# The attention part of a mixer kernel: operands packed by the host, inner products in column halves, scores a chunk ahead, one batch after the other

## The edit

- The host packs the inputs: `qk` holds q and k of a chunk already with the head dimension on the partitions, `kv` holds k and v with the tokens on the partitions (so k is loaded twice), each 512 KB a chunk in 4 KB rows. Tokens of k and v lie in reverse order in a chunk. The transposes of q and k and the four copies that served them are gone.
- The product inside a chunk is turned round: V is now the stationary operand (64 columns), the decayed scores are the moving one (128 columns), and the two heads of a pair write to PSUM partitions 0 to 63 and 64 to 127. The output is thereby `x` with the dimension on the partitions, as the router wants it; four transposes bring it back to tokens for `keep`.
- Scores are made one chunk ahead, in two pairs of PSUM banks.
- The batches run one after the other, unrolled. The first chunk of a batch has no term from the state, the last makes no update.
- The decay table is no longer made by matmuls: DVE makes the powers in all partitions (`pw`), and eight DMAs of 64 KB, four from SP and four from ACT, read one partition of it (0 for the even heads, 64 for the odd ones) 128 times, each time one element on.
- The copy `xT` goes from DVE to ACT; the high parts of the first expert's weights go from POOL to ACT.

```diff
@@ shared
+        def decay_rows(eng, a, pair):
+            at = a * DH * HP * 2 * P + pair * 2 * P
+            powers = bass.AP(pw.tensor, at, [[HP * 2 * P, 1], [1, P], [1, P]])
+            eng.dma_start(decay[:, a, pair, :], powers).then_inc(s["decay_in"], 16)
@@ SP
-            load_qk(0, 0)
-            load_q(1, 0)
-            sp.wait_ge(s["tables_in"], 64)
...
+            load_qk(0)
+            load_kv(0)
+            sp.wait_ge(s["powers_done"], 1)
+            for pair in range(HP):
+                decay_rows(sp, 0, pair)
+            for t in range(1, RING):
+                load_qk(t)
+                load_kv(t)
...
+            for t in range(RING, NT):
+                sp.wait_ge(s["scores_ps"], 2 * (t - RING) + 2)
...
+                load_qk(t)
+                sp.wait_ge(s["o_ps"], t - RING + 1)
+                sp.wait_ge(s["kdec_done"], nth_update(t - RING) + hands_on(t - RING))
+                load_kv(t)
+                if t - 2 < CH:
+                    load_first(t - 2)
@@ POOL
+            pool.wait_ge(s["decay_in"], 128)
...
+            for t in range(2, NT):
+                if hands_on(t):
+                    decayed_k(t)
+                if t - 3 in range(CH):
+                    first_low(t - 3)
@@ ACT
+            for t in range(NT):
+                xT_copy(t)
+                if t > 0:
+                    keep_copy(t - 1)
+                if t - 2 in range(CH):
+                    first_high(t - 2)
+            keep_copy(NT - 1)
@@ DVE
+            for t in range(NT):
+                if t + 1 < NT:
+                    decayed_scores(t + 1)
+                if hands_on(t):
+                    if has_state(t):
+                        old_state(t)
+                    new_state(t)
+                if t + 1 < NT and has_state(t + 1):
+                    scale_q(t + 1)
+                if t > 0:
+                    logits_copy(t - 1)
+            logits_copy(NT - 1)
@@ PE
-                    for h in range(H):
-                        pe.matmul(psO[:, h * DH:(h + 1) * DH], lhsT=AT[b][:, h % 2, h // 2, :], rhs=v_sb[u][:, h * DH:(h + 1) * DH],
-                                  start=(h == 0), stop=False, skip_group_check=True)
+            def within_chunk(t):
+                pe.wait_ge(kv_in[t % RING], 16 * (t // RING) + 16)
+                pe.wait_ge(s["AT_done"], 2 * t + 2)
+                if t >= 1:
+                    pe.wait_ge(s["xT_done"], t)
+                for pair in range(HP):
+                    for a in range(2):
+                        h = 2 * pair + a
+                        mm = pe.matmul(psO[DH * a:DH * (a + 1), pair * P:(pair + 1) * P], lhsT=kv_sb[t % RING][:, 1, h * DH:(h + 1) * DH],
+                                       rhs=AT[t % 2][:, a, pair, :], start=(pair == 0), stop=not has_state(t), skip_group_check=True)
...
+            scores(0)
+            keep_warm(24)
+            pe.wait_ge(s["wg_in"], 16)
+            for t in range(NT):
+                if t + 1 < NT:
+                    scores(t + 1)
+                if hands_on(t):
+                    update(t)
+                within_chunk(t)
+                if has_state(t):
+                    from_state(t)
+                if t > 0:
+                    x_logits(t - 1)
+                    x_transposes(t - 1)
+            x_logits(NT - 1)
+            x_transposes(NT - 1)
```

More of the change, by code:

```diff
@@ L34, with mixer_kernel @@
 P = 128
[L37 to L40, removed]
+def mixer_kernel(nc, qk, kv, lam2, w_gl, w1, w2, mu, w_k, w_v, w_r, out):
+    B, S, D = out.shape
+    DH = 64
+    H = D // DH
+    E = w1.shape[0]
     F = w1.shape[2]
@@ L112, in mixer_kernel @@
         a_bufs = lay(PART1, RAW,
[L113 to L121, removed]
+                     *[(f"qk_sb{i}", [P, 2, HP, P]) for i in range(RING)], *[(f"kv_sb{i}", [P, 2, D]) for i in range(RING)],
+                     *[(f"{n}{i}", [P, HP, P]) for n in ("qsT", "state", "xT") for i in range(2)],
+                     *[(f"kdec{i}", [P, D]) for i in range(2)], *[(f"AT{i}", [P, 2, HP, P]) for i in range(2)],
+                     ("dstate", [P, HP, P]), ("decay", [P, 2, HP, P]))
+        qk_sb, kv_sb = a_bufs[0:RING], a_bufs[RING:2 * RING]
+        qsT, state, xT, kdec, AT = (a_bufs[2 * RING + 2 * i:2 * RING + 2 * i + 2] for i in range(5))
+        dstate, decay = a_bufs[-2:]
         (x_tok,) = lay(KEEP, TEMP, ("x_tok", [P, XW]))
@@ L151, in mixer_kernel @@
         omu_sb = sb("omu_sb", [P, 2, KD])
[L152 to L153 removed]
+        lam_sb = sb("lam_sb", [P, HP])
         logits = sb("logits", [P, NT, E + 1])
@@ L306, in load_early @@
[L306 to L319, removed]
@@ L326, in raw_free @@
+            for k in range(CH):
+                sp.wait_ge(s["part_p"], k + 1)
+                (load_w2 if k % 2 else load_w1)(1, k // 2, s["raw_in"])
             def raw_free(r, c):
@@ new lines, in new_state @@
+            def new_state(t):
+                u = nth_update(t)
+                dve.wait_ge(s["update_ps"], u + 1)
+                if t >= 1:
+                    dve.wait_ge(s["o_ps"], t)
+                for a in range(2):
+                    r = slice(DH * a, DH * (a + 1))
+                    out_block, added = state[u % 2][r, :, r], by(psU[:, :], HP)[r, :, r]
+                    if has_state(t):
+                        ins = dve.tensor_tensor(out_block, added, dstate[r, :, r], ALU.add)
+                    else:
+                        ins = dve.tensor_copy(out_block, added)
+                ins.then_inc(s["state_done"], 1)
@@ new lines, in update @@
+            def update(t):
+                u = nth_update(t)
+                pe.wait_ge(s["kdec_done"], u + 1)
+                pe.wait_ge(kv_in[t % RING], 16 * (t // RING) + 16)
+                if u >= 1:
+                    pe.wait_ge(s["state_done"], u)
+                for pair in range(HP):
+                    c = slice(pair * P, (pair + 1) * P)
+                    mm = pe.matmul(psU[:, c], lhsT=kdec[u % 2][:, c], rhs=kv_sb[t % RING][:, 1, c], start=True, stop=True)
+                mm.then_inc(s["update_ps"], 1)
@@ L961, in x_logits, with from_state @@
+            def from_state(t):
+                u = nth_update(t - 1)
+                pe.wait_ge(s["qs_done"], FIRST + u + 1)
+                pe.wait_ge(s["state_done"], u + 1)
+                for pair in range(HP):
+                    mm = pe.matmul(psO[:, pair * P:(pair + 1) * P], lhsT=state[u % 2][:, pair, :], rhs=qsT[t % 2][:, pair, :],
+                                   start=False, stop=True, skip_group_check=True)
+                mm.then_inc(s["o_ps"], 1)
             def x_logits(t):
-                pe.wait_ge(s["xT_done"], FIRST + t + 1)
+                pe.wait_ge(s["xT_done"], t + 1)
@@ L1194 @@
     arrays, args = {}, []
-    for name in _INS:
-        a = _np.ascontiguousarray(inputs[name])
+    for name, a in _packed(inputs).items():
         arrays[f"in_{name}_dram"] = a
```

343 lines of the change are left out of this document (142 added, 201 removed).

## The computation

```python
Dmask = np.where(rel >= 0, lam[:, None, None] ** rel[None, :, :], 0.0)
lam_pow = lam[:, None, None] ** (pos[None, :, None] + 1)
for b in range(nb):
    qb, kb, vb = (q[:, :, sl], k[:, :, sl], v[:, :, sl])
    intra = np.einsum('bhic,bhjc->bhij', qb, kb) * Dmask[None]
    intra = np.einsum('bhij,bhjd->bhid', intra, vb)
    inter = np.einsum('bhid,bhde->bhie', qb * lam_pow[None], kv_state)
    out[:, :, sl] = intra + inter
    rev_pow = lam[:, None, None] ** (block - 1 - pos[None, :, None])
    kv_state = lam_block[None, :, None, None] * kv_state + np.einsum('bhsd,bhse->bhde', kb * rev_pow[None], vb)
```

## Baseline

| | us |
|---|---|
| device time, median of 3 runs | 533.63 |
| lowest and highest | 531.44, 534.05 |
| profiled execution, first to last instruction | 531.6 |
| PE busy | 498.8 (94%) |
| DVE busy | 286.4 (54%) |
| ACT busy | 198.7 (37%) |
| POOL busy | 159.9 (30%) |

### Profiler output for the unedited kernel

One profiled execution on the slowest core, in us unless ns is written; L12 is line 12 of the kernel. 1 busy time (PEld: TensorE's weight loads), 2 busy tenths in 40 slices (PEclk: granted clock), 3 DMA queues, 4 the chain that ended last, 5 costly groups with the idle time before them and its releaser, 6 DMA issues.

```text
span 531.6 us, 8613 instructions
## 1 busy us (share of the span) xinstructions
PE 498.8 (94%) x2895; PEld 432.4 (81%) x2896; DVE 286.4 (54%) x481; ACT 198.7 (37%) x335; POOL 159.9 (30%) x120
## 2 busy tenths in 40 slices
PE   7899999998689999999999999659999999999997
PEld 7799999896568787877787878539889989988985
DVE  2557777683556564746574747357435444534511
ACT  1322332204226262626262626236525534544410
POOL 1137666244523534343434444371000000000000
PEclk9999999999799999999999999958999999999999
DMA  5999975124474757574758561052000001001001
GB/s 120 176 299 274 231 190 156 40 84 165 153 237 148 248 161 237 164 250 131 244 164 307 182 234 40 20 163 75 1 31 30 1 20 39 0 20 39 0 21 39
DMA packets 66181, 68.27 MB, mean 128 GB/s; under 512 B 44008, under 2 KB 45552, under 8 KB 66160
## 3 DMA queue, kind: packets, MB, share of 16 engines
q1 hardware_dynamic: 56752, 51.91, 33.5%
q0 software_dynamic: 3360, 11.07, 6.6%
q10 hardware_dynamic: 6048, 5.01, 2.9%
HBM read 56.94 MB, written 11.05 MB: 128 GB/s over the span
## 4 chain that ended last, share of the span: by engine, by line
PE 71%; DVE 8%; issue 6%; ACT 4%; DMA 4%; POOL 3%; ACTq 2%; POOLq 1%; DVEq 0%; SPq 0%
PE bank L1035 17%; PE bank L1037 16%; PE bank L1036 16%; PE bank L1003 4%; DVE wl L809 4%; ACT wh L523 3%; PE bank L950 3%; PE bank L984 2%; PE bank L1058 2%; PE bank L1007 2%; PE bank L997 2%; PE bank L965 2%; POOL xs_dram L419 2%; PE bank L1044 1%; DVE y_sb L824 1%
## 5 line engine op out<-in xcount | busy, mean ns | idle before, releaser
L809 DVE TENSOR_TENSOR wl<-raw,wh 128x1024 fp32r<-128x1024 f32 x48 | 81.1, 1730 | 1.0
L384 POOL TENSOR_TENSOR wl<-raw,wh 128x1024 fp32r<-128x1024 f32 (+1 forms) x24 | 70.1, 2922 | 2.7 <-POOL wh L382 1.4
L1035 PE MATMUL bank<-wh,hh 128*128 128x512 f32 x128 | 53.5, 418 | 3.4 <-DVE hl L803 2.1
L803 DVE TENSOR_TENSOR hl<-bank,hh 128x512 fp32r<-128x512 f32 x32 | 22.1, 689 | 63.3 <-ACT hh L519 63.2
L1035 PE MATMUL bank<-wh,xh 128*128 128x512 f32 x128 | 51.7, 404 | 1.5 <-DVE xl L841 1.5
L514 ACT ACTIVATE h_sb<-bank 128x512 f32<-128x512 f32 x32 | 19.1, 596 | 90.9 <-PE bank L1037 58.3
L1037 PE MATMUL bank<-wh,hl 128*128 128x512 f32 x128 | 50.9, 397 | 0.0
L1036 PE MATMUL bank<-wl,hh 128*128 128x512 f32 x128 | 50.6, 395 | 0.0
L1037 PE MATMUL bank<-wh,xl 128*128 128x512 f32 x128 | 50.4, 394 | 0.0
L1036 PE MATMUL bank<-wl,xh 128*128 128x512 f32 x128 | 50.0, 391 | 0.0
L523 ACT ACTIVATE wh<-raw 128x1024 fp32r<-128x1024 f32 x48 | 48.9, 1053 | 0.0
(11 more groups left out here) (175 smaller groups left out, 1012.4 us busy)
## 6 DMA issues: line engine op xcount, KB each, us to landing
raw<-in_moe_w_dram SPq DMA_DIRECT2D x64, 512.0 KB, 4.8
x_tok<-xs_dram POOLq DMA_DIRECT2D x16, 258.0 KB, 4.3
ys_dram<-y_sb ACTq DMA_DIRECT2D x16, 256.0 KB, 2.9
q_sb<-in_q_dram SPq DMA_DIRECT2D x13, 256.0 KB, 4.8
k_sb<-in_k_dram SPq DMA_DIRECT2D x13, 256.0 KB, 5.1
v_sb<-in_v_dram SPq DMA_DIRECT2D x12, 256.0 KB, 5.4
out_dram<-o_sb SPq DMA_DIRECT2D x12, 256.0 KB, 2.0
raw<-in_moe_w_k_dram SPq DMA_DIRECT2D x4, 512.0 KB, 4.5
```

What stands on the lines that cost most here:

```text
L384: pool.tensor_tensor(out=parts[i][1][:, bass.ds(c, 1), :], in0=w, in1=parts[i][0][:, bass.ds(c, 1), :].bitcast(F32), op=ALU.subtract).then ...
L803: dve.tensor_tensor(hl[:, 4 * g:4 * g + 4, :], by(psT[g][:, :], 4), hh[:, 4 * g:4 * g + 4, :].bitcast(F32), ALU.subtract).then_inc(s["hl_d ...
L809: dve.tensor_tensor(parts[1 - p][1][:, c, :], raw[:, c, :], parts[1 - p][0][:, c, :].bitcast(F32), ALU.subtract).then_inc(s["part_l"], 1)
L1035: pe.matmul(ps, lhsT=a_high, rhs=b_high, start=start, stop=False)
```

## Timing with the edit

The kernel now needs 3.6% less time.

| | before | changed |
|---|---|---|
| median, us | 533.36 (4 runs) | 514.56 (4 runs) |
| lowest and highest | 531.44, 534.05 | 513.64, 515.82 |
| profiled execution, first to last instruction | 531.6 | 512.1 |

The ratio is 0.964, with a 95% interval of 0.962 to 0.967: 18.8 us less. The profiled execution's own device time is 513.64, 1.5 above its span. The forecast was 510.4 with a range of 502 to 522.

The account below looks back on a forecast made before the run. PE was taken to bound attention. Start 18.4, clock 2.0, loop 57.0, then 0.8 and 0.5 put the router's first step at 78.7, 24.0 earlier; 531.6 - 24.0 + 0.8 = 508.4, plus 2.0 gives 510.4 us, range 502 to 522.

Parts of the forecast that it names:

- the likeliest case: Whole kernel: the forecast itself, 510.4 us, with its own range 507 to 514 and a chance of 42 in 100.
- PE bounds the stage, and goes on bounding it: Twelve attention chunks: PE sets the time before and after; a full chunk falls from 6.91 to 5.25 us.
- W: PE's product inside a chunk, 16 passes: 1.09 us if column halves run side by side, 1.76 if not; 1.73 before.
- The loop: Attention from the second chunk's scores to the last in-loop output transposes: PE's pieces sum to 57.0 us, 83.1 before.
- The start: Before the loop: decay table landed at 16.7 us, second chunk's q and k behind it, its scores at 18.4.
- The clock: PE idle from 10.3 to 18.4 us at the start drops its clock to half: 2.0 us lost.
- The tail: After the last chunk: dummy transposes wait for the last `keep` copy, so `codeT` comes 0.8 us later.
- The rest carried over: From the router's first step to the end: nothing changed, 428.9 us carried over as before.
- the halves take turns: Rival, product inside the chunk: column halves run one after the other, +8.0 us, 518.4; chance 14 in 100.
- The table lands fast: Rival, start: second chunk's scores from 13.0 us and no clock loss, -5.4 - 2.0, so 503.0; chance 17 in 100.
- DVE, POOL or the loads last: Rival, attention chunks: these bound the chunk instead of PE, likelier 3 to 8 us more, about 516; chance 22 in 100.
- Slower: Rival, start: eight table transfers served one after another, landing at 43.3, +26.7 us, 537.1; chance 3 in 100.

Follow-up runs that it names:

- the late update: PE's state update moved behind the product from the state, instead of between scores and product inside the chunk, against the changed kernel: 513.5 us.

## Afterwards

### Why the prediction was right, and where it was off

The time fell as forecast, by 18.8 us where 23.2 were forecast; 514.6 is inside the range, and just above the likeliest case's own 507 to 514. It was partly luck: three errors that made the time longer (together 5.3) were partly offset by others that made it shorter. Point by point:

- **PE bounds the stage, and goes on bounding it**: right. PE was busy 53.77 of 53.77 us in the loop's middle, and PE work put back came back one for one.
- **W, the product inside the chunk**: forecast 1.09, measured 1.02. The halves overlap (1.51 in turns). The rule of the Trainium skill ("TensorE: Matmul & The Clock Gate", The mechanism), that weight loads on the same row group do not overlap with products, would have left it near 1.73. The trace does not agree: the loads of this piece, 136 ns each, started 109 ns apart on each half while earlier products were in flight, and did so in turns as well. The Trainium skill's page "TensorEngine Tiling (Array Packing)" (When to Use Tiling) names this very change, the swap of the two operands with column tiling, and by its Theoretical Speedup it gives up to twofold; measured were 1.73 / 1.02 = 1.7.
- **The loop**: forecast 57.0, measured 62.2, of which 1.8 are the half clock. Of the other 3.4, the step that failed was that I took the update and the product from the state at their old rows and put the changes of mode (between the whole array and its row or column halves) wholly inside the scores' 1.09. Leaving a half-array mode costs up to 0.20 us on the piece behind: the update 10 x 0.20 = 2.0, and the product from the state 10 x 0.14 = 1.4 (it has 1.09 too, but its old row of 0.95 already held 0.06 over the update's 0.89), and 0.2 on one logits piece. The output transposes, now behind the logits, add 11 x 0.05 = 0.5, and W takes off 12 x 0.07: 3.3 together. The row that says so was in my hands: eight transposes behind the scores at 1.02, four behind other work at 0.44. The Trainium skill says it in words ("TensorEngine Tiling (Array Packing)", Key Properties): changing the tiling mode drains the engine; it gives no price.
- **The start**: forecast 16.7 for the table and 18.4 for the second scores, measured 19.7 and 20.05, so 1.7 late. The table's 3.0 were partly offset by luck: I let the load come 1.8 behind the table, and it came only 0.2 behind it, since both were under way together. For the table the cause was named and is shown: from eight partitions it came at 14.5. By the Trainium skill ("SBUF — State Buffer", Door 1) the table would have been 2 us later than my count, at 18.7; I should have had 2.6, since its 11.6, an estimate, stand in the place of my 9.0, and thus 19.3. The trace agrees better with that than with my own row: 19.7. Measured, half a megabyte out of two partitions took from about 7 to 19.7, the time for issue and completion included: 0.26 MB / 12.7 us = 21 GB/s each, somewhat below the 27 a port of the Trainium skill. That these transfers also hold up their own queue, for up to 2.4 us an issue on SP and 3.8 on ACT, I had not priced. It is not shown that the narrow source is the reason: from eight partitions single issues still took up to 2.4, though the four of SP together took 4.7 in place of 5.7.
- **The clock**: forecast 2.0 lost, measured 0.99 + 0.82 = 1.8 in the two pieces, and 1.7 in the kernel that keeps PE busy.
- **The tail**: forecast +0.8, measured +1.0; the stretch from the last loop transposes to the router's first step 1.1 for 1.3.
- **The rest carried over**: forecast as before, measured 1.2 us shorter from `codeT` to the end (425.3 for 426.5). The difference goes with the clock: before, it was still at half when the mixer's first products ran, here it came back about when they began. The stretch of the first products (columns as above), before:

```profile
358.60:362.00 3.40, 3.40 (x13) 3.40 (x12) 3.28 (x7) 2.75 (x6) 2.39 (x3) 0.50 0.71 198
```

and after:

```profile
340.90:345.00 4.10, 4.10 (x25) 4.10 (x24) 3.92 (x8) 3.34 (x8) 2.52 (x3) 0.96 0.71 204
```

The same by the chain of waits, where the first thirteen products before took 0.32 each, and all but the first here 0.17 to 0.18; before:

```profile
358.96 0.32 PE bank L1035
```

and after:

```profile
341.51 0.17 PE bank L1026
```

All 14 profiled executions fall into two groups by this. In six, the kernel before among them, the clock came back 3.5 us or more behind the first product's start, and `codeT` to the end took 426.5 to 427.6; in the other eight it came back within 2 us, and the stretch took 425.2 to 426.0. What decides the group is not shown: kernels whose code there is the same lie in both, so this 1.2 is luck, and no worth of the change.

The sum closes: +1.7 (start), +3.4 (loop), -0.2 (clock), -0.2 (to the router), +0.2 (dummies), -1.2 (rest) = 3.7, and 508.4 + 3.7 = 512.1, the profiled span.

Of the rivals, *the halves take turns* is refuted by their measured overlap. *The table lands fast* is refuted. *DVE, POOL or the loads last* is refuted in the loop: PE has no gap there, and with the high parts back on POOL nothing moved. *Slower* named the right mechanism at the wrong size: the transfers slowed each other down, though not to one after another. Two parts of the change were not run by themselves: the order of the batches, and the 4 KB rows of the loads.

### What to carry to other kernels

Where the chain of waits never leaves PE, price a change by PE's pieces, and price each piece by what stands ahead of it: behind a half-array piece the next full-array piece cost 0.14 to 0.20 us more here, so group the pieces by mode (0.2 us a chunk for the late update). Alternate the column halves; the same sixteen passes, half by half, cost half as much again, and it would have been more without the overlap at the seam. When DMAs spread a table out of SBUF, let them read it from several of the partitions that hold it (eight were tried, four apart), not from one or two, and look at what else is queued behind it: two transfers that end at the same time must both be moved before the time falls.

### What the runs showed that was not expected

- A pass with 64 stationary and 128 moving columns starts 109 ns behind the one before it on its column half, no sooner than a pass of 128 and 128 (109 to 112 ns), though its weight load is shorter (136 ns for 192). The gain is wholly in the other half, whose pass starts 7 ns behind.
- The eight 64 KB DMAs out of two SBUF partitions took a median of 7.9 us to land and up to 9.2, and out of eight partitions 4.5 and up to 5.7. An issue of one held its queue for as much as 3.8 us (2.4 from eight partitions).
- Keeping PE busy through the 8.3 us of the gather's wait did not keep the clock up behind it: it fell among the transposes that followed, in groups of four and eight with gaps of 0.2 to 1.0 us between them.
